# Attention with early gates, a shorter memory and a new order of steps, ahead of an MLP and experts

**Profile.** The page is one execution under the profiler, slowest core; times in us unless marked ns, Lnnn a source line. Parts: engine busy times, 40 slices in busy tenths (PEclk is TensorE's granted clock), DMA queues, the critical chain, the costliest instruction groups (busy, mean ns, idle before and its releaser), DMA issues.

```text
span 682.9 us, 9905 instructions
## 1 busy us (share of the span) xinstructions
PE 656.8 (96%) x3702; PEld 563.2 (82%) x3702; DVE 267.6 (39%) x449; ACT 165.0 (24%) x326; POOL 186.8 (27%) x151
## 2 busy tenths in 40 slices
PE   3998999999999999999899999999999999999998
PEld 1786778788878888888699998999899998989987
DVE  9779997433362224222413222232231222313222
ACT  5244344222232223222311121111111111111111
POOL 6834687000781000000680003820028300000000
PEclk9599786999999999999999999999999999999999
DMA  8155443000131000000130000310003000001011
GB/s 267 63 161 165 143 133 90 1 1 0 47 92 32 1 0 0 0 0 0 53 102 15 0 0 28 92 50 0 0 15 96 27 0 0 0 0 38 0 38 38
DMA packets 19283, 30.59 MB, mean 45 GB/s; under 512 B 3296, under 2 KB 12128, under 8 KB 19264
## 3 DMA queue, kind: packets, MB, share of 16 engines
q1 hardware_dynamic: 19264, 30.33, 14.9%
HBM read 28.36 MB, written 1.97 MB: 44 GB/s over the span
## 4 chain that ended last, share of the span: by engine, by line
PE 85%; DVE 11%; issue 2%; ACT 1%; DVEq 0%; ACTq 0%
PE bank L481 45%; PE bank L566 8%; PE bank L564 8%; PE bank L565 8%; PE bank L517 4%; PE bank L523 4%; PE bank L520 2%; PE bank L364 2%; DVE qd L753 1%; PE bank L384 1%; DVE pr L742 1%; DVE vw L748 1%; DVE tok L786 1%; DVE mem L758 1%; PE bank L392 1%
## 5 line engine op out<-in xcount | busy, mean ns | idle before, releaser
L481 PE MATMUL bank<-xx,wab 128*128 (+1 forms) x960 | 236.4, 395 | 0.3 <-DVE xx L767 0.3
L481 PEld LDWEIGHTS bank<-xx,wab 128*128 128x128 f32 x960 | 178.3, 188 | 40.2 <-DVE xx L767 0.6
L868 DVE SCALAR_TENSOR_TENSOR act_l<-bank,act_h 128x512 fp32r<-128x512 f32 x96 | 66.3, 691 | 242.6 <-ACT act_h L679 242.6
L679 ACT ACTIVATE act_h<-bank 128x512 fp32r<-128x512 f32 x96 | 57.5, 599 | 288.2 <-PE bank L481 288.2
L303 POOL TENSOR_TENSOR wab<-raw,zeros 128x768 fp32r<-128x768 f32 (+2 forms) x32 | 41.9, 1311 | 204.2 <-PE bank L523 120.7
L481 PE MATMUL bank<-xx,ex 128*128 x384 | 95.4, 393 | 0.0
L481 PEld LDWEIGHTS bank<-xx,ex 128*128 128x128 f32 x384 | 70.9, 189 | 12.9
L828 DVE TENSOR_TENSOR prod<-prod,bank 128x512 f32<-128x512 f32 x36 | 24.8, 688 | 106.4 <-PE bank L481 106.4
L564 PE MATMUL bank<-ex,act_h 128*128 128x320 f32 x192 | 59.7, 311 | 3.3 <-DVE act_l L868 3.3
L566 PE MATMUL bank<-ex,act_l 128*128 128x320 f32 x192 | 59.9, 312 | 0.0
L565 PE MATMUL bank<-ex,act_h 128*128 128x320 f32 x192 | 59.8, 311 | 0.0
(11 more groups left out here) (114 smaller groups left out, 745.8 us busy)
## 6 DMA issues: line engine op xcount, KB each, us to landing
raw<-w SPq DMA_DIRECT2D x16, 320.0 KB, 2.9
raw<-w SPq DMA_DIRECT2D x16, 256.0 KB, 2.6
nat_s<-nat SPq DMA_DIRECT2D x12, 324.0 KB, 4.2
qk_s<-qk SPq DMA_DIRECT2D x24, 160.0 KB
raw<-w SPq DMA_DIRECT2D x16, 128.0 KB, 2.7
tok<-o_gate SPq DMA_DIRECT2D x3, 640.0 KB, 5.8
raw<-w_out SPq DMA_DIRECT2D x6, 320.0 KB, 4.2
raw<-w_a SPq DMA_DIRECT2D x4, 384.0 KB, 8.4
```

What stands on the lines that cost most here:

```text
L481: last = nc.tensor.matmul(psum, a, b, start=start and i == 0, stop=stop and i == len(passes) - 1)
L679: nc.scalar.activation(act_h[:, f % 2, :], bank[f % 4][:, :], ACT.Relu).then_inc(hh_ready, 1)
L868: nc.vector.scalar_tensor_tensor(act_l[:, f % 2, :], bank[f % 4][:, :], 0.0, act_h[:, f % 2, :].bitcast(F32), ALU.max, ALU.subtract).then_ ...
```

**Old kernel.**

| what | before |
| --- | --- |
| time, median of 3 runs | 681.66 us (680.31 to 690.4) |
| the profiled execution, time and span | 684.82 us, span 682.9 us |
| mean granted TensorE clock | 0.963 of full |
| PE, matmuls | 656.8 us busy (96%) |
| DVE (VectorE) | 267.6 us busy (39%) |
| ACT (ScalarE) | 165.0 us busy (24%) |
| POOL (GpSimd) | 186.8 us busy (27%) |
| 34 to 118 us, DVE busy tenths | mostly 9 and 10 |

**Task.**

```python
batch, n_heads, seq, head_dim = (2, 8, 768, 40)
for t in range(S):
    m_new = np.maximum(f_gate[:, :, t] + m, i_gate[:, :, t])
    f_stab = np.exp(f_gate[:, :, t] + m - m_new)
    i_stab = np.exp(i_gate[:, :, t] - m_new)
    m = m_new
    C = f_stab[:, :, None, None] * C + i_stab[:, :, None, None] * np.einsum('bhd,bhe->bhde', vt, kt)
    n = f_stab[:, :, None] * n + i_stab[:, :, None] * kt
    h_tilde = np.einsum('bhde,bhe->bhd', C, qt)
    nq = np.einsum('bhd,bhd->bh', n, qt)[:, :, None]
    denom = np.maximum(np.abs(nq), 1.0)
    o = 1.0 / (1.0 + np.exp(-o_gate[:, :, t]))
    y[:, :, t] = o * h_tilde / denom
# then, with x the 1536 tokens of width 320:
x = (x @ w_a * (x @ w_b)) @ w_out                                  # d_ff 1536
out = sum(p[:, e:e + 1] * (np.maximum(x @ w1[e], 0) @ w2[e]) for e in range(4))   # width 1024
```

**Modification.**

- Gates: one scan for the running maximum over all positions, then only the first two chunks are worked out and split on VectorE (16 rows x 256). The other four chunks are laid out over 64 rows x 128 by DMA (l_f, l_i, and l_m from g_m) and worked out on VectorE before the steps begin; three DMAs carry the parts into cum3.
- The order of the steps is new on TensorE, ScalarE and VectorE, and their loops are unrolled. Scores of a step are 8 matmuls that alternate between two groups of rows; before, 4 of one group and 4 of the other were apart.
- The memory has 41 columns for each pair of heads, and the carried outputs are 8 matmuls of 40 rows and 41 columns instead of 4 of 128 and 128.
- The decays of the carried part are written back into PSUM and read there by VectorE; their last column goes to eg_last.
- GpSimd weights the values (vw), between the pieces of weights. The gating (tok) stays on VectorE, with unchanged operations.
- Weight pieces are loaded and split at most one for each step in the attention (10 of 18 in it), and the first four steps' queries and values are loaded ahead of them.

```diff
...
-        eg = sb("eg", [P, 2, PAIRS, P], F32, attn)
+        eg_last = sb("eg_last", [P, 2, PAIRS, 1], F32, attn)
...
-        mem = sb("mem", [P, B, PAIRS, P], F32, attn)
+        mem = sb("mem", [P, B, PAIRS, V1], F32, attn)
...
+        cum3 = sb("cum3", [80, NC, 2, P], BF16, attn)
...
+                if t == 0:
+                    for x, i in ((l_f, 1), (l_i, 0)):
+                        sp.dma_start(x[:, :], gates[i][:, FIRST:S].rearrange("h (c t) -> h c t", t=P)).then_inc(late_gates_in, 16)
+            for n in range(4):
+                load_queries(n)
+                load_values(n)
+            sp.wait_ge(late_parts, 1)
+            for part in range(3):
+                sp.dma_start(cum3[32 * part:32 * part + 2 * H, EARLY:NC], l_parts[:, part]).then_inc(late_cum_in, 16)
+            load_mlp_piece(0)
+            load_mlp_piece(1)
+            piece = 2
+            for n in range(4, STEPS):
+                load_queries(n)
+                load_values(n)
+                load_mlp_piece(piece)
+                piece += 1
...
+            def weigh_values(n):
+                s, b = n % 4, n % 2
+                pool.wait_ge(nat_in[s], 16 * (n // 4 + 1))
+                pool.wait_ge(decay_ready, 2 * n + 2)
+                if n >= 2:
+                    pool.wait_ge(upd_ready, n - 1)
+                v = nat_s[:, s, DM:DM + H * V1].rearrange("p (j g v) -> p g j v", g=2, v=V1)
+                to = vw[:, b].rearrange("p (j g) v -> p g j v", g=2)
+                for g in range(2):
+                    done = nc.gpsimd.tensor_tensor(to[:, g], v[:, g], dec[:, b, g, :, P - 1:P].to_broadcast([P, PAIRS, V1]), ALU.mult)
+                done.then_inc(vw_ready, 1)
+            weigh_values(0)
+            for n in range(STEPS):
+                if n + 1 < STEPS - 2:
+                    weigh_values(n + 1)
+                if n < 10:
+                    mlp_piece(n)
+            for i in range(10, NMLP):
...
+            def exponents(n, g):
+                c, b = n // 2, n % 2
+                if c >= EARLY:
+                    pe.wait_ge(late_cum_in, 48)
+                if n > 0:
+                    pe.wait_ge(decay_ready, 2 * n + (g - 1))
                 nc.tensor.matmul(ps_e[g][:, :], ident_b[:, :], mask_b[:, :, :].rearrange("p a t -> p (a t)"), start=True, stop=False)
...
                 for j in range(PAIRS):
...
+                    last = nc.tensor.matmul(ps_e[g][:, j * P:(j + 1) * P], sel_h[0:80, b * H + 2 * j + g, :], cum3[0:80, c, 0, :],
+                                            start=False, stop=(j == PAIRS - 1))
+                last.then_inc(exps_ready, 1)
+            def scores(n):
+                s = n % 4
+                pe.wait_ge(qk_in[s], 32 * (n // 4 + 1))
+                if n > 0:
+                    pe.wait_ge(probs_ready, 2 * n)
+                for j in range(PAIRS):
+                    for g in range(2):
+                        rows = slice(ODD * g, ODD * g + D)
+                        last = nc.tensor.matmul(ps_s[g][:, j * P:(j + 1) * P], qk_s[rows, s, 1, j, :], qk_s[rows, s, 0, j, :],
+                                                start=True, stop=True)
                 last.then_inc(scores_ready, 1)
...
+            def carried_outputs(n):
...
+                if n < 2:
+                    pe.wait_ge(mem_clear, 1)
+                    pe.wait_ge(ps_clear, 1)
+                else:
+                    pe.wait_ge(mem_ready, n - 1)
...
                 for p in range(PAIRS):
...
+                    for g in range(2):
+                        rows = slice(ODD * g, ODD * g + D)
+                        nc.tensor.matmul(ps_ot[ODD * g:ODD * g + V1, p * P:(p + 1) * P], mem[rows, b, p, :], qd[rows, b, p, :],
+                                         start=(p == 0), stop=False, skip_group_check=True)
...
+            def update(n):
+                s, b = n % 4, n % 2
+                pe.wait_ge(vw_ready, n + 1)
+                if n > 0:
+                    pe.wait_ge(mem_ready, n)
+                else:
+                    pe.wait_ge(ps_clear, 2)
...
+                    rows, at = slice(ODD * (h % 2), ODD * (h % 2) + D), (h // 2) * V1
...
+            def step(n):
+                more = n + 1 < STEPS
+                if more:
+                    exponents(n + 1, 0)
+                    exponents(n + 1, 1)
+                carried_outputs(n)
+                if not more:
+                    turn_x(1)
+                own_outputs(n)
+                if more:
+                    scores(n + 1)
+                    query_exponents(n + 1)
+                if n < STEPS - 2:
+                    update(n)
+                elif more:
+                    turn_x(0)
+                else:
+                    turn_x(2)
+                    turn_x(3)
+                if n == 0:
+                    pe.wait_ge(late_u, 1)
+                    nc.tensor.transpose(ps_n[:, EARLY * 2 * H:NC * 2 * H], l_i[:, :], ident[0:LATE, 0:LATE]).then_inc(late_u_turned, 1)
+                if more:
+                    turn_outputs(n)
...
+            act.wait_ge(m_ready, 1)
+            for c in range(LATE_CHUNKS):
+                at = FIRST + c * P
+                act.dma_start(l_m[c:LATE:LATE_CHUNKS, :], g_m[:, at:at + P + 1]).then_inc(late_m_in, 16)
...
+            def decays(n, g):
+                b = n % 2
+                act.wait_ge(exps_ready, 2 * n + (g + 1))
+                act.wait_ge(ucol_ready, 1 if n // 2 < EARLY else 2)
                 for j in range(PAIRS):
...
+                    last = nc.scalar.activation(dec[:, b, g, j, :], ps_e[g][:, j * P:(j + 1) * P], ACT.Exp, bias=key_term(n // 2, b * H + 2 * j + g))
                 last.then_inc(decay_ready, 1)
...
+            def query_decays(n):
                 act.wait_ge(qdec_ready, n + 1)
...
+                if n >= 2:
+                    act.wait_ge(mem_ready, n - 1)
+                by_pair = ps_q[:, :].rearrange("p (a t) -> p a t", a=PAIRS)
+                nc.scalar.activation(eg_last[:, n % 2], by_pair[:, :, P - 1:P], ACT.Exp).then_inc(last_ready, 1)
+                act.wait_ge(last_ready, n + 1)
+                nc.scalar.activation(ps_q[:, :], ps_q[:, :], ACT.Exp).then_inc(eg_ready, 1)
+            def step(n):
+                more = n + 1 < STEPS
+                if more:
+                    decays(n + 1, 0)
+                    decays(n + 1, 1)
+                else:
+                    x_hi(1)
+                act.wait_ge(ot_ready, n + 1)
+                nc.scalar.copy(ot[:, n % 2].rearrange("p a t -> p (a t)"), ps_ot[:, :]).then_inc(ot_copied, 1)
+                if more:
+                    query_decays(n + 1)
+                if n == STEPS - 2:
+                    x_hi(0)
+                elif not more:
+                    x_hi(2)
+                    x_hi(3)
...
+            nc.vector.tensor_tensor_scan(g_m[:, 1:S + 1], g_f[:, :], g_i[:, :], NEG, ALU.add, ALU.max).then_inc(m_ready, 1)
+            dve.wait_ge(m_ready, 1)
+            then(nc.vector.tensor_tensor(e_t[:, :], g_f[:, early], g_m[:, early], ALU.add))
+            then(nc.vector.tensor_tensor(e_t[:, :], e_t[:, :], g_m[:, 1:FIRST + 1], ALU.subtract))
+            for c in range(EARLY):
+                at = c * P + 1
+                then(nc.vector.tensor_tensor_scan(e_c[:, at:at + P - 1], ones[0:2 * H, 1:P], e_t[:, at:at + P - 1], 0.0, ALU.mult, ALU.add))
...
+            def early_parts(i, x, ready):
...
+                then(nc.vector.tensor_copy(part(0), whole))
+                then(nc.vector.tensor_tensor(left, whole, part(0), ALU.subtract))
+                nc.vector.tensor_copy(part(1), left)
+                then(nc.vector.tensor_copy(mid, left))
+                nc.vector.tensor_tensor(part(2), left, mid, ALU.subtract).then_inc(ready, 1)
+            early_parts(0, e_c, early_c)
+            then(nc.vector.tensor_tensor(e_u[:, :], g_i[:, early], g_m[:, 1:FIRST + 1], ALU.subtract))
+            nc.vector.tensor_tensor(e_u[:, :], e_u[:, :], e_c[:, :], ALU.subtract).then_inc(early_u, 1)
+            first_column = e_t[:, :].rearrange(by_chunk, t=P)[:, :, 0:1].to_broadcast([2 * H, EARLY, P])
+            dve.wait_ge(early_u, 1)
+            dve.wait_ge(early_c, 1)
+            then(nc.vector.tensor_tensor(e_c[:, :].rearrange(by_chunk, t=P), e_c[:, :].rearrange(by_chunk, t=P), first_column, ALU.add))
+            dve.wait_ge(early_u_turned, 1)
+            nc.vector.tensor_copy(ucol[:, 0:EARLY * 2 * H], ps_n[:, 0:EARLY * 2 * H]).then_inc(ucol_ready, 1)
...
+            early_parts(1, e_c, early_f)
+            late_steps = [0]
+            def then_late(op):
+                late_steps[0] += 1
+                op.then_inc(late_step, 1)
+                dve.wait_ge(late_step, late_steps[0])
+            dve.wait_ge(late_gates_in, 32)
+            dve.wait_ge(late_m_in, 16 * LATE_CHUNKS)
+            l_c, l_b = l_cum[:, 0, :], l_cum[:, 1, :]
+            then_late(nc.vector.tensor_tensor(l_f[:, :], l_f[:, :], l_m[:, 0:P], ALU.add))
```

(148 more changed lines are left out.)

216 lines of the change are left out of this document (72 added, 144 removed).

**Forecast.** It took VectorE to limit the attention's steps, then a TensorE loop of about 6.8 us; 681.7 less 16 us (twelve steps) and 3 us (opening) gave about 663 us. It predicted 664 us, range 652 to 676.

**Effect.** Change in run time: -3.1%.

The changed kernel takes 663.28 us (median of 4 runs, 662.29 to 668.17), the kernel before 685.08 us in runs beside it (680.31 to 690.4). The ratio is 0.9694, with a 95% interval of 0.9595 to 0.9793. The profiled execution has a span of 660.8 us (before 682.9 us).

What follows compares the result with a forecast made beforehand.

Steps and rivals of the forecast that it cites:

- The first step of the argument: MLP and experts behind the attention's 12 steps run at TensorE's pace, unchanged, so the gain is what the attention gives up.
- VectorE as the limit of the old steps: In the attention's steps VectorE is the limit; relieved of some 2.5 us, it would need under 6 us a step.
- the weighted values: In the steps, taking the values' weighting off VectorE removes 10.5 us over ten steps, 1.05 us a step.
- The decayed queries: In the steps on VectorE, from 1.16 to about 0.68 us, like the similar product with one operand in PSUM; saves 0.5 us.
- The memory updates: Four in a step on VectorE, shortened from 336 ns to some 150 ns each by estimate, saving 0.7 us.
- The loop through TensorE: In the steps, scores, pr products, memory, qd, carried and own outputs take over as limit at about 6.8 us.
- The overlap of scores from alternating rows: On TensorE, alternating row groups may overlap like own outputs (83 ns an instruction against 166 ns); scores cost 2.8 us a step.
- 16 us to gain: From first decays to the MLP's first matmul, twelve steps of 8.1 us give back 1.3 us each.
- The opening: Before the steps, 256 columns end sooner, but output gates' sigmoids and late-chunk DMAs hold the first step until about 21 us: 3 us gained.
- The forecast's strongest way to a slower kernel: Carried outputs and scores don't overlap, weighting waits behind a late weight piece, clock falls: steps 8.5 us or more, kernel about 687 us.

**Why the prediction was right, and what in it was not.**

**The time and the limit.** The forecast was 664 us (652 to 676) and the kernel took 663.28 us. That the two differ by less than 1 us is partly luck: the forecast took some 18 us off 681.7 us, while the kernel before took 685.08 us in the runs beside it and the gain was 21.8 us. The first step of the argument, that the MLP and the experts run at TensorE's pace and the attention's time is the whole gain, held: they took 560.5 us before and 561.4 us after, and the MLP's first matmul moved from 122.43 to 99.36 us.

**The main cause.** In most of the attention's steps, VectorE's operations with both operands in SBUF no longer wait for GpSimd's operations on the weights. The clearest evidence is the kernel before with GpSimd's weight splitting held back until after the steps and its old order untouched: the nine steps from the third to the last took 56.2 us instead of 75.0 (6.2 us each instead of 8.3). That is 18.8 us of the 21.6 us that the change gained there; the changed kernel takes 53.4 us. As a whole that variant took 686.39 us, since the MLP then waited for its weights. From the other side, the changed kernel with the values' weighting and the SBUF operand of the decayed queries back on VectorE, and GpSimd free of the steps, took 679.84 us instead of 663.28, and its nine steps 67.0 us; part of that is the plain work of the weighting, 0.64 us a step. The gating on 128x320 alone took 0.49 us and beside a GpSimd operation 2.02 us.

**VectorE as the limit of the old steps.** The forecast said so. VectorE was indeed busy for 67.9 of the 75.0 us of the nine steps, and the change took the right operations off it, but the busy time was in good part waiting. With GpSimd held back VectorE needed 44.9 of 56.2 us for the same work, and TensorE was busy throughout. The forecast took the weighted values at 1.05 us a step; the 18 weightings of its row are nine steps, so 1.17 us, and their plain work is 0.64 us. The decayed queries came out at 678 ns (forecast 0.68 us), but the forecast gave PSUM as a plain saving by likeness to another row, without the reason. What the runs show is that this operation is held by GpSimd when both operands are in SBUF and not when one is in PSUM; written back to read from SBUF, it took 1029 ns and the nine steps 6.4 us each in place of 5.9 (the kernel 667.84 us, within the noise of the change). The memory updates were expected at 150 ns and took 249 ns in the mean (0.75 us for the four in the steady steps, against 1.03 us before): 0.3 us saved where 0.7 us was the estimate.

**A cost that went through TensorE's clock.** The forecast had no term for it in the kernel before. In the nine steps the mean granted clock was 0.83, and 1.00 both with GpSimd held back and in the changed kernel. Three of the nine steps ran mostly at 0.50 and took 9.4, 9.4 and 11.7 us. An estimate from these rows: 75.0 us at 0.83 are 12.8 us less than as much time at full clock, and TensorE was idle for 6.4 us (68.6 of 75.0 us busy); together 19.2 us, close to the 18.8 us that holding GpSimd back gained. By this estimate the waits cost more through the clock than by themselves. No run kept the waits and the clock apart.

**A saving that was missed.** The sum had no term for the gating of the outputs, an operation that the change leaves as it is. Its two parts cost 0.66 and 1.27 us in the mean before. After, they cost 0.22 and 0.49 us in the steady steps, because GpSimd now waits for the decays and weights values first, and up to 1.51 and 2.12 us in the last ones, where GpSimd has no more values to weight (0.37 and 0.79 us in the mean of all). With the weighting back on VectorE and GpSimd's waits kept, the gating rose to 2.12 us beside a piece, the nine steps to 6.7 us each, and the kernel took 670.87 us.

**The loop through TensorE.** It was right that a loop of scores, products, memory, decayed queries, carried and own outputs would take over; in the profile after, the chain goes through exactly these. It was put at 6.8 us, without its terms, and runs at 5.82 us once the clock is up. The overlap of scores from alternating rows was taken as possible and is real: 16 instructions take 1.12 us at full clock, where 8 of one row group took 1.10 us before. The Trainium skill, "TensorEngine Tiling (Array Packing)", Key Properties, says that separate tiles of the array can work in parallel, and this agrees. With the scores in groups of one row group the 16 took 1.65 us, the steady step 6.36 us and the kernel 665.18 us, so the overlap is worth 0.54 us a step but was no large part of the total.

**The errors that cancelled.** From the first decays to the MLP the forecast had 16 us to gain and 15.2 us were gained, 6.9 us a step in the mean of twelve. That mean hides two kinds of steps: steady ones of 5.8 us, and two of 11.0 and 9.7 us at half clock, which no term held. So the step as forecast was a hit by luck. The opening was put at 3 us and measured 24.74 - 16.87 = 7.9 us: the output gates and the load of the exponential's table were done at 15.5 us and not at about 21 us. Most of this lead was lost: at the third step's carried outputs the changed kernel was only 3.5 us ahead, as TensorE's clock stayed at 0.50 until 40 us, where before it was back by 36 us. The tail behind the last carried outputs cost 2.0 us more. Holding back GpSimd's work on the late gates in the kernel before brought the first decays 3.9 us forward, so about half of the lead can be had by that; the kernel took 685.86 us and was not quicker, with the held work now beside its first steps.

**The way to slower.** The forecast's strongest way to a slower kernel named a late weight piece, non-overlapping matmuls and a falling clock at 8.5 us a step or more. Only the last happened, for the two early steps and again behind the last carried outputs. Even with VectorE's work put back and GpSimd free, nine steps averaged 7.4 us.

**What stays open.** Whether the opening's lead would last with a full clock in the second and third step was not tried, nor was the short memory undone by itself, and the new order without the overlap was not set against the old one. With the waits for GpSimd taken out of the kernel before, some 3 us of its nine steps (56.2 less 53.4) are left for everything else in the change.

**What to carry to other kernels.**

When VectorE looks full, read the same operation beside a busy and beside an idle GpSimd: if both of its operands are in SBUF, part of its busy time may be a wait, which the profile books as work. Such a wait is removed by leaving one operand in PSUM, or by a semaphore that makes GpSimd start when VectorE is past its SBUF-only operations; moving work to GpSimd can help doubly when it pushes GpSimd's other work behind them. Read the granted clock of TensorE in the same stretch: here the larger part of the cost, by the estimate above, came through it. And a shorter opening is worth less than its length if the stage behind it runs at half clock: of 7.9 us here 3.5 us were left at the third step.

**What was not expected of the hardware.**

- Copies and casts with a single operand in SBUF are held up by GpSimd too: the cast of 16x256 took 0.28 us alone and 1.19 us beside it, the copy of 128x8 of the kernel before 0.16 and 0.45 us.
- The length of the hold goes with GpSimd's operation, not with VectorE's: the 128x64 gating took 1.50 us instead of 0.22 beside one of 1.47 us, the 128x320 gating 2.02 us instead of 0.49 beside one of 1.80 us.
- Carried outputs on two separate quarters of the array (40 rows, 41 columns, 128 moving columns) take 1.07 us for 16 instructions at full clock in the timeline; as 8 of 128 rows and 128 columns they took 1.11 us. The split saved TensorE next to nothing; what it saved is in the memory updates.
- TensorE's clock stood at 0.50 for 20 us although the engine was busy for 4.00 of 4 us in three of the four windows from 20 to 36 us, and for 2.54 us in the other (24 to 28 us). In the kernel before it stood at 0.50 from 15 to 35 us, with TensorE busy for 3.56, 3.17, 3.55 and 4.00 of 4 us from 16 to 32 us.
